# Where a gate's row and column sums run: from one long GpSimd chain to VectorE, between the first expert's tiles

**Profile.** The page is one execution under the profiler, slowest core; times in us unless marked ns, Lnnn a source line. Parts: engine busy times, 40 slices in busy tenths (PEclk is TensorE's granted clock), DMA queues, the critical chain, the costliest instruction groups (busy, mean ns, idle before and its releaser), DMA issues.

```text
span 2468.4 us, 47830 instructions
## 1 busy us (share of the span) xinstructions
PE 2239.2 (91%) x20070; PEld 1406.5 (57%) x20070; DVE 1126.2 (46%) x1710; ACT 715.1 (29%) x1388; POOL 645.3 (26%) x566
## 2 busy tenths in 40 slices
PE   2568888888888897999799999999999999999999
PEld 2457777776777783554355555555555555555555
DVE  7877778778777632222222222222222222222222
ACT  2455445555554541111111111111111111111111
POOL 6455666656556623444200000000000000000000
PEclk9779998999999998999899999999999999999999
DMA  3210111011100021001001001001001000000000
GB/s 82 72 20 15 21 21 21 9 21 21 21 15 15 5 104 51 0 0 52 0 0 51 0 0 51 0 0 51 0 0 51 0 0 0 0 0 0 26 24 27
DMA packets 92624, 52.32 MB, mean 21 GB/s; under 512 B 75696, under 2 KB 89008, under 8 KB 92112
## 3 DMA queue, kind: packets, MB, share of 16 engines
q1 hardware_dynamic: 89632, 44.14, 6.6%
q10 hardware_dynamic: 2864, 6.30, 0.7%
HBM read 45.72 MB, written 4.72 MB: 20 GB/s over the span
## 4 chain that ended last, share of the span: by engine, by line
PE 70%; DVE 12%; issue 10%; POOL 5%; ACT 3%; DMA 0%; POOLq 0%; DVEq 0%; SPq 0%
PE pC L684 13%; PE pP L671 13%; PE pZ L671 13%; PE pA L684 6%; PE pB L684 6%; PE pM L587 6%; PE pM L601 5%; DVE off L1110 2%; POOL sums L819 2%; PE pC L417 2%; PE pP L448 1%; DVE IP L1125 1%; DVE Z L1119 1%; PE pP L433 1%; PE pZ L452 1%
## 5 line engine op out<-in xcount | busy, mean ns | idle before, releaser
L671 PE MATMUL pP<-x,wf 128*128 x1728 | 407.6, 381 | 36.9 <-DVE h L1288 36.7
L671 PE MATMUL pZ<-x,wf 128*128 x1728 | 404.3, 379 | 0.0
L1017 ACT ACTIVATE h<-pP 128x512 f16<-128x512 f32 x192 | 114.7, 597 | 977.4 <-PE pP L671 977.4
L684 PE MATMUL pC<-wf,h 128*128 128x384 f16 x2304 | 382.2, 326 | 0.0
L684 PEld LDWEIGHTS pC<-wf,h 128*128 128x128 f16 x2304 | 225.4, 98 | 149.0
L671 PEld LDWEIGHTS pP<-x,wf 128*128 128x128 f16 x1728 | 169.7, 98 | 238.2 <-DVE h L1288 37.6
L671 PEld LDWEIGHTS pZ<-x,wf 128*128 128x128 f16 x1728 | 169.1, 98 | 204.2 <-issue 0.6
L1288 DVE SCALAR_TENSOR_TENSOR h<-pP,h 128x512 f16<-128x512 f32 x192 | 132.8, 692 | 280.6 <-ACT h L1017 280.6
L743 POOL TENSOR_TENSOR off<-aph,negmask 128x1024 f16<-128x1024 f16 x96 | 219.5, 2297 | 143.8 <-ACT aph L876 143.8
L587 PE MATMUL pM<-x,wf 128*128 128x256 f16 x1728 | 234.7, 285 | 9.3 <-DVE g L1193 6.6
L1288 DVE SCALAR_TENSOR_TENSOR h<-pZ,h 128x512 f16<-128x512 f32 x192 | 132.8, 692 | 237.6 <-ACT h L1017 237.6
(11 more groups left out here) (173 smaller groups left out, 2591.8 us busy)
## 6 DMA issues: line engine op xcount, KB each, us to landing
stage<-in_moe_w SPq DMA_DIRECT2D x16, 1536.0 KB, 10.1
k_in<-in_k SPq DMA_DIRECT2D x24, 192.0 KB, 4.1
x<-in_q SPq DMA_DIRECT2D x24, 192.0 KB, 3.9
v_in<-in_v SPq DMA_DIRECT2D x24, 192.0 KB, 2.9
out<-out_sb SPq DMA_DIRECT2D x5, 768.0 KB, 3.6
x<-in_moe_w_in ACTq DMA_DIRECT2D x1, 3072.0 KB, 11.8
x<-in_moe_w_out ACTq DMA_DIRECT2D x1, 3072.0 KB, 13.1
out<-out_sb SPq DMA_DIRECT2D x1, 576.0 KB, 3.0
```

The source lines that it names most:

```text
L671: ins = pe.matmul(pH[f % 2][:, :], a, m, start=kd == 0 and i == 0, stop=kd == KD - 1 and i == 2)
L684: ins = pe.matmul(dst[:, 0:DM], a, m, start=f == 0 and i == 0, stop=f == FT2 - 1 and i == 2)
L1017: nc.scalar.activation(hbuf[:, 0, f, :], pH[f % 2][:, :], ACT.Relu).then_inc(s_hh_ready, 1)
```

**Old kernel.**

| what | value |
|---|---|
| median of three runs | 2466.52 us (2464.80 to 2470.38) |
| the profiled execution | 2470.09 us, span 2468.4 us |
| mean granted TensorE clock | 0.962 of full speed |
| PE busy | 2239.2 us (91% of the span) |
| PEld busy | 1406.5 us (57%) |
| DVE busy | 1126.2 us (46%) |
| ACT busy | 715.1 us (29%) |
| POOL busy | 645.3 us (26%) |

**Task.**

```python
def _moe2_ref(x, w_gate, w1, w2):       # x 3072 x 384, w_gate 384 x 8, w1 8 x 384 x 1024, w2 8 x 1024 x 384
    logits = x @ w_gate
    logits = logits - logits.max()
    P = np.exp(logits)
    for _ in range(8):
        P /= P.sum(1, keepdims=True) + 1e-09
        P /= P.sum(0, keepdims=True) + 1e-09
        P *= N / E
    out = np.zeros((N, D), dtype=np.float32)
    for e in range(E):
        h = np.maximum(x @ w1[e], 0.0)
        ye = h @ w2[e]
        out += P[:, e:e + 1] * ye
    return out
```

**Patch.**

- The rounds leave GpSimd. `step`, `half_sums` and `reciprocals` go, with their buffers `minus_one` and `psum`. GpSimd keeps the all-reduces: one for the maximum, and in each of the 8 rounds one of 8 columns, `col_part` into `col_sums`, between which nothing else stands in its program.
- VectorE copies the logits out of pL into `probs` (new), waits for that copy, takes the maximum from `probs`, and then gives the first counts.
- ScalarE's exponential (`weights`) moves behind block 0 of expert 0 in its program, and works in place on `probs`. Expert 0's blocks are written out on ScalarE and VectorE instead of looped.
- The rounds stand in VectorE's program (`balance`), one round behind tile 0 and one behind tile 2 of each of blocks 0 to 3. Each call first divides by the column sums of the round before (`scale_columns`, four linked instructions; it waits for the all-reduce), then by the row sums, and leaves the partial column sums (`scale_rows`, five). `balance(8)` and `pscl` stand in block 4, ahead of its four tiles.
- Blocks 4 and 5 of expert 0 are multiplied by their weights as their banks are emptied; GpSimd multiplies only blocks 0 to 3 (`LATE` = 4) afterwards.
- Tile 3 of expert 0 waits for the copy of the logits, not for the exponential.

```diff
 # TensorE
-                            pe.wait_ge(s_exp_done, 1)
+                            pe.wait_ge(s_logits_out, 1)
 # GpSimd (step, half_sums, reciprocals and the eight rounds removed)
             pool.wait_ge(s_lmax_part, 1)
-            step(nc.gpsimd.memset(minus_one[:, :], -1.0))
-            step(nc.gpsimd.partition_all_reduce(lmax[:, 1:2], lmax[:, 0:1], 128, RMAX))
+            nc.gpsimd.partition_all_reduce(lmax[:, 1:2], lmax[:, 0:1], 128, RMAX).then_inc(s_lmax_step, 1)
+            pool.wait_ge(s_lmax_step, 1)
             nc.gpsimd.tensor_scalar(lmax[:, 2:3], lmax[:, 1:2], -1.0 / (SX * SWG), None, ALU.mult).then_inc(s_lmax_all, 1)
-            pool.wait_ge(s_exp_done, 1)
-            for it in range(8):
...
+            for it in range(ITERS):
+                pool.wait_ge(s_col_part, it + 1)
+                nc.gpsimd.partition_all_reduce(col_sums[:, :], col_part[:, :], 128, RADD).then_inc(s_col_sums, 1)
+            pool.wait_ge(s_pscl, 1)
-            for n in range(NBLK):
-                pool.wait_ge(s_ye_added, SUB * (n + 2))
+            for n in range(LATE):
 # ScalarE
+            for n in range(NBLK):
+                expert_block(0, 0, True, n)
+                if n == 0:
+                    weights()
 # VectorE
             dve.wait_ge(s_logits_done, NT)
-            nc.vector.tensor_reduce(lmax[:, 0:1], pL[:, 0:NT * NE], AX.X, ALU.max).then_inc(s_lmax_part, 1)
+            nc.vector.tensor_copy(probs[:].rearrange("p t e -> p (t e)"), pL[:, 0:NT * NE]).then_inc(s_logits_out, 1)
+            dve.wait_ge(s_logits_out, 1)
+            nc.vector.tensor_reduce(lmax[:, 0:1], probs[:].rearrange("p t e -> p (t e)"), AX.X,
+                                    ALU.max).then_inc(s_lmax_part, 1)
+            def scale_columns(it):
+                dve.wait_ge(s_col_sums, it + 1)
+                link(nc.vector.tensor_scalar(sums[:, 0, 0:NE], col_sums[:, :], EPS, None, ALU.add))
+                link(nc.vector.reciprocal(sums[:, 1, 0:NE], sums[:, 0, 0:NE]))
+                link(nc.vector.tensor_scalar(sums[:, 2, 0:NE], sums[:, 1, 0:NE], float(T) / NE, None, ALU.mult))
+                link(nc.vector.tensor_tensor(probs[:, :, :], probs[:, :, :],
+                                             sums[:, 2, 0:NE].unsqueeze(1).to_broadcast([128, NT, NE]), ALU.mult))
+            def scale_rows(it):
+                if it == 0:
+                    dve.wait_ge(s_exp_done, 1)
+                link(nc.vector.tensor_reduce(sums[:, 0, :], probs[:, :, :], AX.X, ALU.add))
+                link(nc.vector.tensor_scalar(sums[:, 1, :], sums[:, 0, :], EPS, None, ALU.add))
+                link(nc.vector.reciprocal(sums[:, 2, :], sums[:, 1, :]))
+                link(nc.vector.tensor_tensor(probs[:, :, :], probs[:, :, :],
+                                             sums[:, 2, :].unsqueeze(2).to_broadcast([128, NT, NE]), ALU.mult))
+                nc.vector.tensor_reduce(col_part[:, :], probs[:].rearrange("p t e -> p e t"), AX.X,
+                                        ALU.add).then_inc(s_col_part, 1)
+            def first_expert():
+                for n in range(NBLK):
+                    low_h(n)
+                    low_next(0, n, n)
+                    if n == LATE:
+                        balance(ITERS)
+                    for t in range(SUB):
+                        dve.wait_ge(s_ye_done, n * SUB + t + 1)
+                        src, dst = pY[t][:, 0:DM], out_sb[:, n * SUB + t, :]
+                        if n < LATE:
+                            nc.vector.tensor_copy(dst, src).then_inc(s_ye_added, 1)
+                        else:
+                            nc.vector.tensor_scalar(dst, src, pscl[:, n * SUB + t, 0:1], None,
+                                                    ALU.mult).then_inc(s_ye_added, 1)
+                        if n < LATE and t % 2 == 0:
+                            balance(2 * n + t // 2)
```

More of the change, by code:

```diff
@@ L796, in _ @@
                         off_diagonal(x, 3)
[L799 to L814, removed]
@@ L1006, in _, with weights, expert_block @@
                     nc.scalar.activation(wf[0][:, 0, :], stage[0][:, :], ACT.Copy, scale=SE1).then_inc(s_e0_hi, 1)
-            act.wait_ge(s_lmax_all, 1)
-            nc.scalar.activation(probs[:].rearrange("p t e -> p (t e)"), pL[:, 0:NT * NE], ACT.Exp,
-                                 bias=lmax[:, 2:3], scale=1.0 / (SX * SWG)).then_inc(s_exp_done, 1)
+            def weights():
+                act.wait_ge(s_lmax_all, 1)
+                nc.scalar.activation(probs[:].rearrange("p t e -> p (t e)"), probs[:].rearrange("p t e -> p (t e)"),
+                                     ACT.Exp, bias=lmax[:, 2:3], scale=1.0 / (SX * SWG)).then_inc(s_exp_done, 1)
+            def expert_block(e, p, convert, n):
+                blk = e * NBLK + n
+                for f in range(FT2):
+                    act.wait_ge(s_h_done, blk * FT2 + f + 1)
+                    nc.scalar.activation(hbuf[:, 0, f, :], pH[f % 2][:, :], ACT.Relu).then_inc(s_hh_ready, 1)
+                    if f == FT2 - 1 and convert:
+                        act.wait_ge(*staged(e, p))
+                        part = ds(n * WC, WC)
+                        nc.scalar.activation(wf[1 - p][:, 0, part], stage[1 - p][:, part], ACT.Copy,
+                                             scale=SE1).then_inc(s_wconv_hi, 1)
             def expert(e, p, convert):
                 with act.Fori(0, NBLK) as n:
[L1014 to L1024, removed]
+                    expert_block(e, p, convert, n)
+            for n in range(NBLK):
+                expert_block(0, 0, True, n)
+                if n == 0:
+                    weights()
             with act.Fori(0, (NE - 2) // 2) as pair:
@@ L1281, in _, with link @@
             dve.sem_inc(s_ye_added, SUB)
-            def expert(e, p, convert, first):
+            linked = [0]
+            def link(ins):
+                linked[0] += 1
+                ins.then_inc(s_sk_step, 1)
+                dve.wait_ge(s_sk_step, linked[0])
+            def scale_columns(it):
[5 more added lines that the diff above has]
+                                             sums[:, 2, 0:NE].unsqueeze(1).to_broadcast([128, NT, NE]), ALU.mult))
@@ new lines, in balance, with low_h @@
+            def balance(it):
+                if it:
+                    scale_columns(it - 1)
+                if it < ITERS:
+                    scale_rows(it)
+                else:
+                    nc.vector.tensor_scalar(pscl[:, :, :], probs[:, :, :], 1.0 / (SX * SE1 * SE2), None,
+                                            ALU.mult).then_inc(s_pscl, 1)
+                    dve.wait_ge(s_pscl, 1)
+            def low_h(blk):
+                for f in range(FT2):
+                    dve.wait_ge(s_hh_ready, blk * FT2 + f + 1)
+                    nc.vector.scalar_tensor_tensor(out=hbuf[:, 1, f, :], in0=pH[f % 2][:, :], scalar=0.0,
+                                                   in1=hbuf[:, 0, f, :], op0=ALU.max, op1=ALU.subtract
+                                                   ).then_inc(s_hl_ready, 1)
@@ L1284, in expert @@
+            def expert(e, p, convert):
                 with dve.Fori(0, NBLK) as n:
                     blk = e * NBLK + n
[L1286 to L1290, removed]
@@ L1291, in expert @@
-                    if convert:
[L1292 to L1297, removed]
+                    low_h(blk)
+                    if convert:
+                        low_next(p, blk, n)
@@ L1298, in expert @@
+                    dve.wait_ge(s_scaled, LATE)
                     for t in range(SUB):
```

49 lines of the change are left out of this document (20 added, 29 removed).

**Outcome.** New time over old: 0.9849, so faster.

The changed kernel takes 2429.5 us, the median of four runs (2428.1 to 2430.9), against 2465.9 us for the kernel before: a ratio of 0.9849 (95% interval 0.9832 to 0.9866), or 36.4 us less. A second comparison gave 2430.5 against 2464.5 us, ratio 0.9855 (0.9838 to 0.9873), 34.0 us less. One of its nine executions of the kernel before took 4703.4 us, almost twice any other, and is left out. Forecast were 2426.5 us and 40.0 us less, in a range of 2421 to 2438. The profiled execution took 2428.14 us, with a span of 2426.4 us.

The account below looks back on a forecast made before the run. TensorE was taken to bound the experts, idle at two stops. Gains of 16.13 + 24.22 less 0.35 us gave 40.0 us, from the median 2466.5 to 2426.5 us; range 2421 to 2438.

Parts of the forecast that it names:

- Stops 1 and 2: TensorE's two idle waits for h's low part, in expert 0's first block and expert 1's second: 16.13 and 24.22 us lost.
- part 1: Start of the experts: VectorE's copy of the logits before the first counts delays TensorE by 0.35 us.
- part 5: Expert 1's second block: with rounds and two scalings off GpSimd, TensorE's wait goes whole, gaining 24.22 us.
- part 2: Expert 0's first block: relu no longer behind the exponential, so 16.13 us go; exponential ready 1.3 us early.
- rival D: Expert 0's start: exponential or its table over 1.3 us late, delaying balance(0); 0 to 3 us lost; 0.86 together with the forecast.
- part 3: Rounds on VectorE in blocks 0 to 3: one balance 2.72 us, hidden in its idle time between tiles.
- part 4: Column sums in blocks 0 to 3: all-reduces without exchanges take 0.55 us with hand-overs, against room of 7.9 us.
- A: Rival: every all-reduce still pays exchanges on both sides, 13.9 us; TensorE stops behind blocks 0 to 3; 2450 to 2458; chance 0.07.
- C: Rival: not faster; each all-reduce lasts 16.9 us, TensorE stops cost 43 us in all, 2470 us; chance 0.02.
- B: Rival: GpSimd's four scalings hold up VectorE's low parts of h, TensorE loses 9.4 us, 2436 us; chance 0.04.

Follow-up runs that it names:

- the trace with both exchanges: Changed kernel with ordinary GpSimd instructions before and after each round's all-reduce, so both code exchanges lie between partial sums and their use: 2459.8 us.
- the trace read: Profiled execution of the kernel before, unchanged, read before the prediction: 2470.09 us.

**Why the prediction was right, and where it missed.**

- **Stops 1 and 2 go whole** (parts 2 and 5): right. No wait of TensorE is left behind its first matmul of the experts.
- **The start moves by 0.35 us** (part 1): 0.39, in the gap before the first bank (0.60 where 0.21 was). But the forecast put the granted clock at full speed there, and that step failed. With the longer gap the clock fell in five traces of seven, for 1.69 us each time, and part 1 had no term for it.
- **Stop 2 is worth 24.22 us** (part 5): this is the term that was mis-sized most. It was the longest of four traces; the other three have 20.3 to 21.3. Its excess over the others is single instructions of GpSimd's chain that ran long, some 2.4 us, and longer waits for its code, as worked out above. The prediction saw that this execution lay 3.6 us above the median, and took 40.0 off both all the same, as if the difference lay outside the stops. With the others' figures the sum is 16.4 + 21.0 - 0.4 - 1.7 = 35.3 us, where 36.4 and 34.0 were measured.
- **The maximum's chain of 16.4 us** (part 2, and rival D) was taken as before and is 9.6 now (926.83 to 936.4), as the exchange has moved ahead of the wait. It changed nothing, for ScalarE had its table to load first and had the exponential done at 947.4, 1.1 us before VectorE began balance(0) at 948.46. So D didn't come either.
- **A balance of 2.72 us** (part 3): 2.86, the partial column sums at 0.50 where 0.36 was taken. The cover held: 0.56 us to spare before tile 3.
- **No exchange between the all-reduces** (part 4, against A and C): right, 0.40 us each, started within 0.15 us of the partial sums. The room was 8.1 us by the changed kernel's rows, where 7.9 was forecast: in the second block the partial sums left at 982.46, the next block's third bank was due at 994.51, and from the sums to there VectorE needs 4.0 us, 2.86 for a balance and 1.1 for the copy and the low part, as long as they took in the trace with both exchanges. A made real cost 30.3 us against the 31 forecast for it (its 13.9 us adds up to 13.8). The Trainium skill (GPSIMD Engine Reference, Instruction dispatch) has approximately 6 us for the first call to a freshly loaded kernel. The 5.95 us in the first round of the trace with both exchanges agree, and the way back to ordinary instructions cost 7.20 there; ahead of the first all-reduce of the kernel before it was 8.21.
- **B, the scalings beside VectorE**: didn't come. They ran from 1072.75 to 1083.65 beside VectorE's tiles of block 4, and the low parts of h took 690 to 693 ns, all 384 of them. The scalings overlapped no low part, neither of h (the next began at 1086.8) nor of weights, so the rule on the shared ports was not put to the test.
- **Two gains that add.** 16.13 and 24.22 were added, which was right for both together. It would have been wrong for stop 1 alone, whose removal gains nothing while the rounds stay on GpSimd.

**What to carry to other kernels.**

Before you add up the stops of the engine that bounds the kernel, ask which chain sets the end of each: if one chain on another engine ends both, taking away the first alone only lengthens the second. A term that is the end of a long chain on a slow engine needs more than one trace, as every delay in it goes to the end. Keep ordinary instructions of GpSimd away from between its all-reduces, or leave the time of the exchange in which nobody waits (here some 8 us for one way, 14 for both); and give an engine its first counts before a wait that they don't depend on.

**What was not expected of the hardware.**

- The exchange of GpSimd's code stands ahead of the wait that the next instruction has in the program: at 911.0 for a maximum that came at 926.8. An ordinary instruction between the wait and the all-reduce, as the `memset` was, puts it behind (930.2, 8.21 us on the path).
- TensorE's clock fell behind two short gaps of 0.93 and 0.60 us with 18 small matmuls between, in five of seven traces. Behind 0.93 and 0.21 us it did not, in four.
- One exchange in each of the four traces of the kernel before took far longer than the others, 9.2 to 9.9 us where the rest of the rounds' took 5.7 to 7.7, and each of the four overlaps the load of the next weights (issued at 1120.57 in the trace read, the wait from 1120.59 to 1129.76). So the 9.2 us of rival C, "once seen", come at one place in each execution; that the load causes them is not shown.
- The restart after a wait of 4.7 to 5.5 us was as slow as after 14 or 36: nine matmuls of 3.4 to 4.0 us instead of 2.1.
